# Moving the block sums between two mixture-of-experts layers from VectorE to GpSimd, with later casts and transposes

## The diff under test

The block sums between the layers leave VectorE and are issued on GpSimd with the helper that the attention uses. VectorE's two remainders of a chunk are spread over the accumulations, the transposes of the third chunk of each group follow the fourth block of `down` instead of the third, and the casts of the last attention chunk are issued after the first unit instead of inside it.

```diff
--- before.py
+++ after.py
@@ -361,6 +361,8 @@
                 nc.gpsimd.partition_all_reduce(col_all[:, :], col_sum[:, :], P, RED.add).then_inc(col_all_ready, 1)
 
             for n in range(CH):
+                pool.wait_ge(x2_copied, 2 * n + 2)
+                x_sums(x2_y, x2_t, x2_summed)
                 pool.wait_ge(x2_hi1_ready, 2 * n + 2)
                 x_low(x2_t, X_T1, 3, n, x2_ready)
 
@@ -474,7 +476,7 @@
             def hidden_high(f, b, src):
                 nc.scalar.activation(h_hi[:, f, b, :], src, ACT.Relu).then_inc(h_hi_ready, 1)
 
-            def unit(k, p, x2=None, y1=None):
+            def unit(k, p, x2=None):
                 for half in range(2):
                     hidden_copy(k, p, 0, half, U_P1)
                 for half in range(2):
@@ -483,8 +485,6 @@
                     x2_out(x2)
                 for half in range(2):
                     hidden_copy(k, p, 3, half, U_U4)
-                if y1 is not None:
-                    y1_high(y1)
                 for half in range(2):
                     act.wait_ge(summed, sums_before(k, p) + (half + 1))
                     hidden_high(2 + half, 1, ups[:, half, U_U4, :])
@@ -506,7 +506,8 @@
                     split_w1_high(k + 1, 0)
                     split_w1_high(k + 1, 1)
 
-            unit(0, 0, y1=CH - 1)
+            unit(0, 0)
+            y1_high(CH - 1)
             logits_to_sbuf()
             unit(0, 1)
             split_w1_high(1, 0)
@@ -710,21 +711,6 @@
                 nc.vector.scalar_tensor_tensor(h_lo[:, f, b, :], src, 0.0, h_hi[:, f, b, :].bitcast(F32),
                                                ALU.max, ALU.subtract).then_inc(h_ready, 1)
 
-            def x2_sums(n):
-                def sub(o, a, b):
-                    return nc.vector.tensor_tensor(o, a, b, ALU.subtract)
-
-                y, t = x2_y, x2_t
-                dve.wait_ge(x2_copied, 2 * n + 2)
-                if n > 0:
-
-                    dve.wait_ge(x2_ready, 3 * n)
-                sub(t[:, 2:4, :], y[1][:, 2:4, :], y[1][:, 0:2, :])
-                then_wait(sub(t[:, 0:2, :], y[1][:, 0:2, :], y[0][:, 0:2, :]))
-
-                then_wait(sub(y[1][:, 0:2, :], y[1][:, 2:4, :], t[:, 0:2, :]))
-                sub(t[:, 4:6, :], y[0][:, 2:4, :], y[1][:, 0:2, :]).then_inc(x2_summed, 1)
-
             def x2_low(n, part):
                 at = slice(n * P, (n + 1) * P)
                 if part == 0:
@@ -736,8 +722,6 @@
                     x_hi[:, m:m + 2, :, at]).then_inc(x2_ready, 1)
 
             def hidden(k, p, x2=None):
-                if x2 is not None:
-                    x2_sums(x2)
                 for half in range(2):
 
                     dve.wait_ge(copied, copies_before(k, p) + (4 + half + 1))
@@ -855,27 +839,20 @@
             hidden(L1_LAST, 1, x2=0)
             for u in range(2 * CPB):
                 add_expert(L1_LAST, 1, u, gate1, E1 - 1, "add")
-                if u == 0:
-                    x2_sums(1)
-                if u == 1:
-                    x2_low(1, 0)
-                    x2_low(1, 1)
+                if u in (1, 2):
+                    x2_low(1, u - 1)
                 if u < 4:
                     split_w1_low(L1_LAST + 1, u)
-                if u == 2:
-                    x2_sums(2)
-                if u == 3:
-                    x2_low(2, 0)
-                    x2_low(2, 1)
+                if u > 3:
+                    x2_low(2, u - 4)
             split_w2(L1_LAST + 1)
             hidden(L1_LAST + 1, 0, x2=3)
             for u in range(2 * CPB):
                 add_expert(L1_LAST + 1, 0, u, gate2, 0, "first")
-                if u in (0, 2):
-                    x2_sums(4 + u // 2)
-                if u in (1, 3):
-                    x2_low(4 + u // 2, 0)
-                    x2_low(4 + u // 2, 1)
+                if u in (1, 2):
+                    x2_low(4, u - 1)
+                if u > 3:
+                    x2_low(5, u - 4)
             w1_sums(L1_LAST + 2)
             hidden(L1_LAST + 1, 1)
             down(L1_LAST + 1, 1, gate2, 0, "first", split_next=True)
@@ -1052,7 +1029,7 @@
                     last.then_inc(down_done, 1)
                     if x2 is not None and u == 0:
                         transpose_x2(x2 + 1)
-                    if x2 is not None and u == 2:
+                    if x2 is not None and u == CPB:
                         transpose_x2(x2 + 2)
 
             def unit(k):
```

## The program it belongs to

```python
for t in range(S):                       # retention, B=2, H=8, S=768, D=64
    state = gamma[None, :, None, None] * state + np.einsum('bhd,bhe->bhde', k[:, :, t], v[:, :, t])
    y[:, :, t] = scale * np.einsum('bhd,bhde->bhe', q[:, :, t], state)
...
# layer 1: gates P from x @ w_gate (exp, then 8 rounds of row and column scaling)
for e in range(E):                       # E=8
    h = np.maximum(x @ w1[e], 0.0)
    out += P[:, e:e + 1] * (h @ w2[e])
...
# layer 2: p = domain_probs / row sums, E=4, the same loop over the output of layer 1
```

## Where the time went without the edit

| what | value |
|---|---|
| time, median of 3 | 1590.92 us (1590.80 to 1591.39) |
| profiled execution | 1590.8 us, span 1589.0 us |
| TensorE busy | 1573.3 us (99%) |
| VectorE, ScalarE, GpSimd busy | 905.6, 449.6, 77.4 us |
| longest waits of TensorE | 3.9 us (for VectorE, L705) and 2.3 us ("issue"), once each |
| granted TensorE clock, mean; in 93.5 to 95.5 us, after the first of these waits | 0.998; 0.50 |
| the four block sums of one chunk between the layers, on VectorE (L715) | 1.68 us |
| one block subtraction of the attention on GpSimd (L309, 128x256), mean | 867 ns; 0.74 us with a start every 0.82 us where it is shortest |
| GpSimd remainder of 128x512 (L319), mean; of 128x768 between the layers | 1357 ns; 2079 ns |

### One profiled run, no edit

The page is one execution under the profiler, slowest core; times in us unless marked ns, Lnnn a source line. Parts: engine busy times, 40 slices in busy tenths (PEclk is TensorE's granted clock), DMA queues, the critical chain, the costliest instruction groups (busy, mean ns, idle before and its releaser), DMA issues.

```text
span 1589.0 us, 21351 instructions
## 1 busy us (share of the span) xinstructions
PE 1573.3 (99%) x8248; PEld 1429.8 (90%) x8248; DVE 905.6 (57%) x1501; ACT 449.6 (28%) x848; POOL 77.4 (5%) x74
## 2 busy tenths in 40 slices
PE   9999999999999999999999999999999999999999
PEld 8889988998998899899889989988899899889988
DVE  6846675565465555554554654658646455555553
ACT  2423222232232133132222322334323223213321
POOL 4820000000000000000000000001000000000000
PEclk9999999999999999999999999999999999999999
DMA  9410010010110110100100101101011011011001
GB/s 197 92 54 27 27 53 27 27 53 1 54 53 0 53 53 0 53 26 26 53 25 28 53 0 54 54 1 54 12 42 54 1 54 53 0 53 35 19 35 72
DMA packets 67163, 64.64 MB, mean 41 GB/s; under 512 B 40608, under 2 KB 40736, under 8 KB 67104
## 3 DMA queue, kind: packets, MB, share of 16 engines
q1 hardware_dynamic: 54336, 61.08, 12.1%
q10 hardware_dynamic: 12768, 2.73, 0.9%
HBM read 60.67 MB, written 3.15 MB: 40 GB/s over the span
## 4 chain that ended last, share of the span: by engine, by line
PE 96%; DVE 2%; DMA 1%; issue 1%; SPq 0%; ACT 0%; POOL 0%; DVEq 0%; ACTq 0%
PE bank L1050 16%; PE bank L1049 16%; PE bank L1048 16%; PE bank L1027 15%; PE bank L1031 14%; PE bank L1029 14%; PE bank L917 1%; PE bank L945 1%; DVE w_lo L591 1%; PE bank L936 0%; PE bank L930 0%; DVE x_lo L591 0%; DMA q_in<-in_q 0%; DMA w_raw<-in_moe_w 0%; PE bank L906 0%
## 5 line engine op out<-in xcount | busy, mean ns | idle before, releaser
L1027 PE MATMUL bank<-x_hi,w_hi 128*128 128x384 f32 x1344 | 451.4, 336 | 6.3 <-DVE ups L705 3.9
L1031 PE MATMUL bank<-x_hi,w_lo 128*128 128x384 f32 x1344 | 450.6, 335 | 0.0
L1029 PE MATMUL bank<-x_lo,w_hi 128*128 128x384 f32 x1344 | 450.4, 335 | 0.0
L1050 PE MATMUL bank<-w_hi,h_lo 128*128 128x512 f32 x1152 | 449.2, 390 | 0.0
L1049 PE MATMUL bank<-w_lo,h_hi 128*128 128x512 f32 x1152 | 449.0, 390 | 0.0
L1048 PE MATMUL bank<-w_hi,h_hi 128*128 128x512 f32 x1152 | 448.7, 389 | 0.0
L777 DVE SCALAR_TENSOR_TENSOR acc<-bank,gate,acc 128x512 f32<-128x512 f32 x252 | 189.1, 751 | 373.6 <-PE bank L1050 373.6
L472 ACT COPY ups<-bank 128x384 f32<-128x384 f32 x288 | 138.8, 482 | 908.8 <-PE bank L1031 908.8
L705 DVE TENSOR_TENSOR ups<-bank,ups 128x384 f32<-128x384 f32 x288 | 155.4, 554 | 190.2 <-ACT ups L472 168.5
L1027 PEld LDWEIGHTS bank<-x_hi,w_hi 128*128 128x128 f32 x1344 | 253.3, 188 | 8.9 <-issue 7.1
L1050 PEld LDWEIGHTS bank<-w_hi,h_lo 128*128 128x128 f32 x1152 | 216.2, 188 | 45.1
(11 more groups left out here) (84 smaller groups left out, 622.5 us busy)
## 6 DMA issues: line engine op xcount, KB each, us to landing
w_raw<-in_moe_w SPq DMA_DIRECT2D x48, 1024.0 KB, 5.0
k_in<-in_k SPq DMA_DIRECT2D x12, 256.0 KB, 3.6
q_in<-in_q SPq DMA_DIRECT2D x12, 256.0 KB, 4.8
v_in<-in_v ACTq DMA_DIRECT2D x10, 256.0 KB, 3.7
out<-acc SPq DMA_DIRECT2D x2, 768.0 KB, 4.1
out<-acc SPq DMA_DIRECT2D x6, 256.0 KB, 2.0
mask<-in_c_mask SPq DMA_DIRECT2D x1, 512.0 KB, 6.3
v_in<-in_v SPq DMA_DIRECT2D x2, 256.0 KB, 6.1
```

The lines of the kernel that those rows point to most:

```text
L1027: nc.tensor.matmul(o, w1_hi[:, w, kc, fs], x_hi[:, x, kc, at], start=start and kc == 0, stop=False, skip_group_check=True)
L1029: nc.tensor.matmul(o, w1_hi[:, w, kc, fs], x_lo[:, x, kc, at], start=False, stop=False, skip_group_check=True)
L1031: last = nc.tensor.matmul(o, w1_lo[:, w, kc, fs], x_hi[:, x, kc, at], start=False, stop=kc == 1, skip_group_check=True)
L1050: last = nc.tensor.matmul(o, h_lo[:, f, b, rows], w2_hi[:, f, :], start=False, stop=(n == UC - 1))
```

## Expected

The prediction took TensorE, busy 99% of the span, to bound the kernel, so only three hand-overs count: logits +5.4, chunk 2 +0.3 and chunk 5 +4.0 sum to +9.7 us, so 1600.6 us, range 1596.0 to 1604.5.

## Measured

Run time went up by 0.77%.

The kernel after takes 1603.39 us in the median (1601.84 to 1603.87), against 1590.86 us (1590.63 to 1591.39) for the kernel before in the same comparison: 12.5 us or 0.77% slower, ratio 1.0077 with a 95% interval of 1.0059 to 1.0094. The profiled execution took 1601.33 us, with a span of 1599.5 us, 10.5 us over the span of before.

The account below looks back on a forecast made before the run.

Parts of the forecast that it names:

- The logits: Before the first logit matmul: casts behind the last ReLU start logits at about 100.8, 3.9 us late, plus 1.5 low clock; +5.4.
- Chunk 2: Before the second layer: GpSimd subtractions take about 3.3 us instead of 1.68, VectorE is relieved; ready near 1086.4, +0.3 us.
- Chunk 5: Before layer 2's second pass: later transposes, slower subtractions and VectorE's second remainder; ready at 1123.9, stall 2.5, low clock 1.5, +4.0.
- The other side: Relieved VectorE releases chunk 2 at 1084.5 (-3.2), subtractions fit before 1121.42, 2.6 us reach TensorE: 1586; chance of faster 0.04.

## Afterwards

### Why the prediction was right

The forecast was 9.7 us more in three hand-overs: the logits, chunk 2 (the last chunk that the first `up` of layer 2 needs) and chunk 5 (the last for its second pass). The time got worse because TensorE, busy 99% of the span before, now waits longer in three places (7.4, 3.7 and 2.4 us, against 0, 2.3 and 0) for data prepared by slower or later-placed work. Two causes of like size make it up: issuing the last attention chunk's casts after the first unit cost 5.4 us when it was the only edit (1596.65 against 1591.27 us), and all the rest of the change cost 5.5 us without it (1596.79). In the second part the engine is the cause: with the block sums back on VectorE, and all else as in that kernel, it took 1591.94 us, 4.85 us less.

- **The logits, forecast +5.4 us.** The forecast was that the two w2 casts take 1.3 instead of 3.9 us, that the chain behind the last ReLU ends at 100.8, that the logits start 3.9 us late and that a low clock behind the stall costs 1.5 more. The casts took 1.30 us, the logits started at 100.54, 3.65 us late, and the lag was 5.15 us when the next stage began, so the low clock cost 1.5. Right in mechanism and size. The terms as written (96.8, then 1.4, 1.3, 2.0 and 0.2 us) add up to 101.7 and not to 100.8; the forecast time comes out only if the second cast runs beside GpSimd's first remainder, as it did: that remainder started at 97.38, the second cast ran from 97.21 to 98.04. The 2.6 us gained on VectorE reached TensorE only as a shorter first wait (1.4 instead of 3.9 us), and TensorE then waited 7.4 us for the logits' input instead.
- **Chunk 2, forecast +0.3 us.** This is the term that was mis-sized: it cost 1.1 us (the lag goes from 5.14 to 6.25 us). Four GpSimd subtractions were put at 3.3 us; they took 3.19 us at chunk 5, where VectorE had little to do, but 4.57 us at chunk 2. There the first of the four took 1.82 us instead of 0.74, beside VectorE's split of w1, and the third 1.07, beside a VectorE remainder. VectorE's remainder of the chunk before, which has to end before chunk 2 can be copied out, was stretched from 0.68 to 2.19 us beside GpSimd's. The forecast priced the subtractions by the attention's shortest rows.
- **Chunk 5, forecast 2.5 us of stall and 1.5 of low clock.** The stall is 2.4 us, and the lag grows by 4.2 us from there to the end. The forecast had chunk 5 ready at 1123.9, with 1.6 us for the subtractions and 0.6 for VectorE's second remainder; it was ready at 1130.26, which is 1123.9 with the lag of 6.34 us taken off, and VectorE's remainder, stretched from 0.68 to 1.63 us, ended 0.55 us behind GpSimd's. In a kernel without the late casts, giving the transposes their old place, one block earlier, shrank this stall to 1.6 us. With the sums on VectorE and the new order kept it was 1.4 us, with the sums on GpSimd and the old order 0.8 us, so the stall is made by both and can't be split into fixed shares.
- **The other side.** The forecast's strongest way to a gain was that a relieved VectorE would release chunk 2 at 1084.5. VectorE's last update of `acc` ended at 1089.44, which is 1084.3 with the lag of 5.14 us taken off, so that part was so. But GpSimd's remainder ended 2.9 us later, at 1092.34, and TensorE waited for that.
- **The sum.** 9.7 us forecast, 10.5 us in the profiled execution, 12.5 us between the medians. The last 2 us go with the clock: executions of the kernel after with a mean granted clock of 0.993 to 0.994 have spans of 1601.3 to 1602.1 us, those with 0.995 to 0.996 have 1599.5 to 1600.1, and the profiled one is the fastest of them. Half-speed stretches that lower the mean by 0.001 cost up to 1.6 us (0.001 of the span). The range of 1596.0 to 1604.5 us held the 1603.39.

The forecast gave every stall behind which it counted a low clock 1.5 us for it; that is a mean and not a rule. Behind the same wait of 2.3 us at the start of layer 2 the granted clock fell to 0.68 over 4 us in the kernel before, and stayed at 1.00 in the profiled execution of the kernel with the late casts alone. Its executions show it too: those with a mean clock of 0.998 took 1594.6 to 1595.1 us, those with 0.995 to 0.997 took 1596.7 to 1597.5.

What stays open: why the full change lost 12.5 us and its two parts 5.4 and 5.5; the interval of the measured loss, 9.4 to 15.0 us, holds their sum too.

### What to carry to other kernels

Where one engine is busy 99% of the time, moving work to an idle engine pays only if the chain to each hand-over gets no longer. Here an idle GpSimd took 3.2 to 4.6 us for what VectorE did in 1.7, in chains that had 1.6 us of slack or none. Price a moved instruction by a row in which the neighbours run that it will meet, above all for GpSimd beside VectorE. And when an operation is issued later to clear a queue, look at the first consumer of its result: the casts stood ahead of 6.2 us of idle ScalarE time and delayed no ReLU; moved behind the ReLUs they held up the logits.

### What the runs showed of the hardware

- **VectorE and GpSimd block each other on operands in SBUF.** In the kernel before, two w2 casts took 3.86 us beside two GpSimd remainders, the last of which ran from 87.67 to 89.96; the casts ended at 90.51. In the kernel after, with GpSimd idle, they took 1.30 us. A VectorE remainder that takes 0.68 us alone took 1.63 us from 1128.63 and ended at 1130.26, with GpSimd's ending at 1129.71. Each time VectorE ended 0.55 us behind GpSimd, as if it had waited for all of it. GpSimd paid as well: a subtraction of 128x256 that started at 1084.51 together with a VectorE split of 128x1024 took 1.82 us instead of 0.74, and the split took its usual 1.21. The Trainium skill, in "SBUF — State Buffer", section "Who interferes with whom", states that the two engines share a port pair as an exclusive lock, and that a VectorE instruction with two SBUF inputs contends with a GpSimd instruction that reads SBUF; the remainders and the split agree. For the casts, which have one input, the same section states that in VectorE's 2-port modes, which casts can enter, the loser blocks for the whole instruction; the 3.86 us agree.
- **VectorE instructions with one input in PSUM did not suffer.** The pair of `ups` additions (128x384) took 1.01 us from 1068.58 beside GpSimd's remainder from 1068.19 to 1070.38, as elsewhere. The same section says that a VectorE instruction with at most one SBUF input, outside the 2-port modes, does not contend; the trace agrees.
- **The low clock does not follow every stall.** In the seven profiled executions it followed each of the eleven waits of 3.7 us and more from the first expert on, four of the five of 2.2 to 2.4 us, and none of the five of 0.8 to 1.6 us; the 1.35 us wait at 90.81 was followed by matmuls at full clock, 0.17 us apart. The Trainium skill, "TensorE: Matmul & The Clock Gate", Part 1, says of the rise of the clock in a run of back-to-back matmuls that its moment varies by 500 ns either way from run to run; what differs here is more, whether the low clock comes at all.
